# Attention in two places per unit, a third buffer for g, and an unrolled last stage

## The diff under test

Each unit's values (`VALUES`) stay at its core slot, and `INTER`, `STATE`, the next unit's `SCORE` and the finish move one slot later, `FADE` and `TRANSPOSE` too; two core slots move by one (11 to 12, 19 to 20). `gbuf` gets three buffers, taken in turn by tile, and tanh in groups 0 and 1 waits for the `g_lo` of three tiles before instead of two. The weight splits of group 0 stand at other slots. TensorE's program of the last stage is written out twice instead of looped; the other engines keep their loops.

```diff
-CORE_IN_GROUP = (2, 11, 19, 27)
+CORE_IN_GROUP = (2, 12, 20, 27)
 OFFSETS = {ARGS: -5, CARRIED: -4, KEYS: -4, EXPS_A: -3, EXPS_B: -2, GATE: -1, WEIGH: -1,
-           VALUES: 0, INTER: 0, STATE: 0, FINISH: 0, FADE: 1, TRANSPOSE: 2}
-IN_SLOT = (ARGS, CARRIED, KEYS, EXPS_A, EXPS_B, GATE, WEIGH, VALUES, SCORE, INTER, FINISH, STATE, FADE, TRANSPOSE)
+           VALUES: 0, INTER: 1, STATE: 1, FINISH: 1, FADE: 2, TRANSPOSE: 3}
+IN_SLOT = (ARGS, CARRIED, KEYS, EXPS_A, EXPS_B, GATE, WEIGH, VALUES, INTER, SCORE, FINISH, STATE, FADE, TRANSPOSE)
...
-            events.append((u + 1, SCORE, core))
+            events.append((u + 1, SCORE, core + 1))
...
-LO_BESIDE = {2: ((2, UP_PART, 0), (2, UP_PART, 1)), 4: ((2, UP_PART, 2),),
-             11: ((1, DOWN_PART, 0), (1, DOWN_PART, 1)), 13: ((3, UP_PART, 0),), 15: ((3, UP_PART, 1),),
+LO_BESIDE = {3: ((2, UP_PART, 0),), 5: ((2, UP_PART, 1),), 8: ((2, UP_PART, 2),),
+             11: ((1, DOWN_PART, 0), (1, DOWN_PART, 1)), 13: ((3, UP_PART, 0),), 16: ((3, UP_PART, 1),),
              17: ((3, UP_PART, 2),), 19: ((2, DOWN_PART, 0), (2, DOWN_PART, 1)),
-             24: ((3, DOWN_PART, 0),), 25: ((3, DOWN_PART, 1),)}
-HI_BESIDE = {1: (2, UP_PART), 10: (1, DOWN_PART), 11: (3, UP_PART), 18: (2, DOWN_PART), 19: (3, DOWN_PART)}
+             25: ((3, DOWN_PART, 0), (3, DOWN_PART, 1))}
+HI_BESIDE = {2: (2, UP_PART), 10: (1, DOWN_PART), 12: (3, UP_PART), 18: (2, DOWN_PART), 24: (3, DOWN_PART)}
+GB = 3
...
-    gbuf, _, _ = sb("gbuf", [P, 2, FB], F32)
+    gbuf, _, _ = sb("gbuf", [P, GB, FB], F32)
...
-        with pe.Fori(0, 2) as r:
+        for r in range(2):
...
-                        up_tile(UPB[f][:, :], slot, f, dyn(g * GT, GT)).then_inc(up2_done, 1)
+                        up_tile(UPB[f][:, :], slot, f, slice(g * GT, (g + 1) * GT)).then_inc(up2_done, 1)
...
-                    if tile >= 2:
+                    if tile >= GB:
                         if g < HOSTS:
-                            act.wait_ge(glo_done, tile - 1)
+                            act.wait_ge(glo_done, tile - GB + 1)
...
-                    go(gbuf[:, i % 2, 0:w], up_bank(g, i)[:, 0:w], ACT.Tanh, scale=GELU / 2).then_inc(tanh_done, 1)
+                    go(gbuf[:, tile_of(g, q, i) % GB, 0:w], up_bank(g, i)[:, 0:w], ACT.Tanh, scale=GELU / 2).then_inc(tanh_done, 1)
```

More of the change, by code:

```diff
@@ L675, in ffn_group @@
                     act.wait_ge(g_done, ptile + 1)
-                    go(g_hi[:, pq % 2, pi, 0:w], gbuf[:, pi % 2, 0:w] if g < HOSTS else UPB[pi][:, 0:w], ACT.Copy).then_inc(ghi_done, 1)
+                    go(g_hi[:, pq % 2, pi, 0:w], gbuf[:, tile_of(g, pq, pi) % GB, 0:w] if g < HOSTS else UPB[pi][:, 0:w], ACT.Copy).then_inc(ghi_done, 1)
                     pending = None
@@ L795, in ffn_group @@
                     src = up_bank(g, i)[:, 0:w]
-                    v.scalar_tensor_tensor(gbuf[:, i % 2, 0:w] if g < HOSTS else src, gbuf[:, i % 2, 0:w], 1.0, src,
+                    v.scalar_tensor_tensor(gbuf[:, tile_of(g, q, i) % GB, 0:w] if g < HOSTS else src, gbuf[:, tile_of(g, q, i) % GB, 0:w], 1.0, src,
                                            ALU.add, ALU.mult).then_inc(g_done, 1)
@@ L958, in _ @@
                 if kind == "up":
-                    lo1(pool, e, g, q, i, gbuf[:, i % 2, 0:GROUPS[g] * P])
+                    lo1(pool, e, g, q, i, gbuf[:, tile_of(g, q, i) % GB, 0:GROUPS[g] * P])
                 for s, part, k in LO_BESIDE.get(slot, ()) if g == 0 else ():
```

## What the kernel has to compute

```python
def _attn_ref(q, k, v, i_gate, f_gate, o_gate):        # 2 x 8 heads x 768 x 40
    for t in range(S):
        m_new = np.maximum(f_gate[:, :, t] + m, i_gate[:, :, t])
        f_stab = np.exp(f_gate[:, :, t] + m - m_new)
        i_stab = np.exp(i_gate[:, :, t] - m_new)
        C = f_stab[:, :, None, None] * C + i_stab[:, :, None, None] * np.einsum('bhd,bhe->bhde', vt, kt)
        n = f_stab[:, :, None] * n + i_stab[:, :, None] * kt
        h_tilde = np.einsum('bhde,bhe->bhd', C, qt)
        denom = np.maximum(np.abs(np.einsum('bhd,bhd->bh', n, qt)[:, :, None]), 1.0)
        y[:, :, t] = 1.0 / (1.0 + np.exp(-o_gate[:, :, t])) * h_tilde / denom

def _moe_ref(x, w_in, w_out):                          # 1536 tokens, 320 -> 2048 -> 320
    h = x @ w_in
    return (h * (1.0 / (1.0 + np.exp(-1.702 * h)))) @ w_out

def _moe2_ref(x, domain_probs, w1, w2):                # 4 experts, 320 -> 1024 -> 320
    p = domain_probs / (domain_probs.sum(-1, keepdims=True) + 1e-09)
    for e in range(4):
        out += p[:, e:e + 1] * (np.maximum(x @ w1[e], 0.0) @ w2[e])
```

## The kernel as it stood

| | before |
|---|---|
| median of 3 runs | 624.84 us |
| profiled execution, time / span | 624.42 / 622.4 us |
| TensorE matmul, busy | 609.2 us (98%) |
| VectorE / ScalarE / GpSimd, busy | 253.2 / 168.5 / 179.5 us |
| chain that ended last: TensorE / GpSimd / ScalarE / issue | 94% / 2% / 1% / 1% |

### Its profile

One profiled execution on the slowest core, in us unless ns is written; L12 is line 12 of the kernel. 1 busy time (PEld: TensorE's weight loads), 2 busy tenths in 40 slices (PEclk: granted clock), 3 DMA queues, 4 the chain that ended last, 5 costly groups with the idle time before them and its releaser, 6 DMA issues.

```text
span 622.4 us, 9334 instructions
## 1 busy us (share of the span) xinstructions
PE 609.2 (98%) x3704; PEld 545.9 (88%) x3708; DVE 253.2 (41%) x549; ACT 168.5 (27%) x359; POOL 179.5 (29%) x125
## 2 busy tenths in 40 slices
PE   7899899999999999999999999999999999999998
PEld 3787799997998989998999999999889999999997
DVE  2443344554444574464333333333233333333332
ACT  2632456434344252222111111111021111111110
POOL 3661568624454235661202311320410000000000
PEclk7656999999998999999999999999999999999999
DMA  7784221213200012230100110111100000000012
GB/s 230 271 322 146 86 99 66 70 63 99 98 1 2 1 51 94 93 136 2 52 18 25 52 43 1 52 43 51 45 1 1 0 1 0 1 1 1 1 42 85
DMA packets 11410, 38.02 MB, mean 61 GB/s; under 512 B 1512, under 2 KB 3464, under 8 KB 11368
## 3 DMA queue, kind: packets, MB, share of 16 engines
q1 hardware_dynamic: 11368, 37.42, 17.4%
HBM read 35.35 MB, written 2.06 MB: 60 GB/s over the span
## 4 chain that ended last, share of the span: by engine, by line
PE 94%; POOL 2%; ACT 1%; issue 1%; DMA 1%; DVE 1%; SPq 0%; POOLq 0%; ACTq 0%; DVEq 0%
PE bank L493 14%; PE bank L495 14%; PE bank L494 14%; PE bank L485 10%; PE bank L484 10%; PE bank L486 10%; PE bank L481 5%; PE bank L482 5%; PE bank L448 4%; PE bank L437 3%; PE bank L457 2%; PE bank L545 1%; PE bank L466 1%; DMA up_raw<-up_d 1%; POOL g_lo L308 1%
## 5 line engine op out<-in xcount | busy, mean ns | idle before, releaser
L493 PE MATMUL bank<-dn_hi,g_lo 128*128 128x320 f32 x576 | 178.7, 310 | 0.0
L495 PE MATMUL bank<-dn_hi,g_hi 128*128 128x320 f32 x576 | 178.0, 309 | 0.0
L494 PE MATMUL bank<-dn_lo,g_hi 128*128 128x320 f32 x576 | 177.9, 309 | 0.0
L711 ACT ACTIVATE g_hi<-bank 128x512 fp32r<-128x512 f32 x96 | 57.4, 598 | 273.7 <-PE bank L486 273.7
L884 DVE SCALAR_TENSOR_TENSOR g_lo<-bank,g_hi 128x512 fp32r<-128x512 f32 x96 | 66.1, 691 | 119.4 <-ACT g_hi L711 119.4
L484 PE MATMUL bank<-xT,up_hi 128*128 128x512 f32 x288 | 112.6, 391 | 0.0
L485 PE MATMUL bank<-xT,up_lo 128*128 128x512 f32 x288 | 112.6, 391 | 0.0
L486 PE MATMUL bank<-xT,up_hi 128*128 128x512 f32 x288 | 112.5, 391 | 0.0
L493 PEld LDWEIGHTS bank<-dn_hi,g_lo 128*128 128x128 f32 x576 | 108.1, 188 | 1.7 <-DVE ysum L804 0.4
L494 PEld LDWEIGHTS bank<-dn_lo,g_hi 128*128 128x128 f32 x576 | 108.1, 188 | 1.2
L495 PEld LDWEIGHTS bank<-dn_hi,g_hi 128*128 128x128 f32 x576 | 108.1, 188 | 0.0
(11 more groups left out here) (99 smaller groups left out, 551.4 us busy)
## 6 DMA issues: line engine op xcount, KB each, us to landing
up_raw<-up_d SPq DMA_DIRECT2D x12, 768.0 KB, 5.4
dn_raw<-down_d SPq DMA_DIRECT2D x12, 640.0 KB, 3.9
negB<-floors_d SPq DMA_DIRECT2D x12, 512.0 KB, 3.9
kvo<-kvo_d SPq DMA_DIRECT2D x12, 488.0 KB, 3.6
qk<-qk_d SPq DMA_DIRECT2D x24, 160.0 KB
carB<-carries_d SPq DMA_DIRECT2D x20, 80.0 KB
out_d<-acc SPq DMA_DIRECT2D x2, 640.0 KB, 3.2
out_d<-acc SPq DMA_DIRECT2D x4, 160.0 KB, 1.8
```

The lines of the kernel that those rows point to most:

```text
L493: mm(dst[:, 0:DM], g_lo[:, par, f, toks], dn_hi[s][:, f, :], start=f == 0, stop=False)
L494: mm(dst[:, 0:DM], g_hi[:, par, f, toks], dn_lo[s][:, f, :], start=False, stop=False)
L495: last = mm(dst[:, 0:DM], g_hi[:, par, f, toks], dn_hi[s][:, f, :], start=False, stop=f == NF - 1)
L711: go(g_hi[:, j % 2, f, :], UPB[f][:, :], ACT.Relu).then_inc(hi2_done, 1)
```

## Timing with the edit

Change in run time: -0.52%.

| | before | after |
|---|---|---|
| median of 20 runs each | 624.92 us (620.63 to 628.76) | 621.82 us (615.35 to 627.01) |
| ratio, 95% interval | | 0.9948 [0.9924, 0.9972] |
| profiled execution, span | 622.4 us | 618.0 us |
| mean granted clock of that execution | 0.962 | 0.975 |

What follows compares the result with a forecast made beforehand. TensorE, busy 98% of the span, was taken to bound the kernel. Savings of 3.8 + 1.39 + 0.4 - 0.3, about 5.3 us, gave a forecast of 619.5 us, range 616.9 to 622.2.

Steps and rivals of the forecast that it cites:

- the losses that it counted as gone: Waits in up tiles of groups 0 and 1, 3.8 us together, and the last stage's loop turn, 1.39 us.
- a loss that it put at 0.3 us: Last unit's transpose comes one slot closer to the group that needs it: up to 0.3 us against the saving.
- the ring over two buffers: Up tiles after first attention, groups 0 and 1: tanh waits for g_lo two tiles before; 2.5 and 1.35 us lost.
- The block of two weight splits in a row: Group 0: one weight split between two g_lo instead of two removes its long block; counted within the 3.8 us.
- the loop's turn: Last stage: the loop over its halves stops TensorE for 1.39 us at its turn; written out, 1.39 us saved.
- it moves some, and it takes away waits: TensorE's matmuls: the diff leaves them as they are, moving some and removing waits; up to 0.3 us stands against it.
- 0.4 us for falls avoided: After attention in group 1 the clock fell, costing 1.75 us; shorter small-matmul stretches may avoid or move it: 0.4 us counted.
- its rival: Two attention places per unit let the clock fall more often: four more falls of 1.75 us, about 626.6 us; slower 0.04.

## Review

### Why the prediction came out where it did

The forecast was 619.5 us, 5.3 us saved; measured were 621.8 us, 3.1 us saved. The direction was right and the time lay within the range, but the sum behind it was not the one that happened: the losses that it counted as gone are gone, a loss that it put at 0.3 us took nearly all of that back, and most of what is left went with the clock. That the time still fell into the range is in part luck.

**Main cause of the outcome.** The move of attention to two places gave back nearly all that the third buffer and the written-out loop won: about 5.2 us won and about 5.1 given back between the first up tile and the end, where the trace before took 564.9 us, of which a stretch at the lower clock took 1.5, and the one after 563.2. The runs agree. Spans vary with the mean granted clock of the run; on straight lines through span against clock, with a slope of 421 us per unit, the change is at 619.9 us and the kernel before at 620.1 at the same clock of 0.970, over 31 and 52 runs: 0.2 us less, with a standard error of about 0.4. The rest goes with the clock, whose mean is 0.9664 before and 0.9713 after (standard errors 0.0008 and 0.0010). At that slope it is 2.0 us, and the mean spans of these runs differ by 2.2. For the runs before of the timed comparison no clock is on record, so its 3.1 us cannot be split by themselves; its interval, 1.75 to 4.75 us, holds the 2.2.

**Right: the ring over two buffers.** The prediction said that tanh waits for the low part of two tiles before, since g has two buffers, and put the loss at 2.5 us in group 0 and 1.35 in group 1. With the third buffer alone in the kernel before, group 0 fell from 78.42 to 76.01 us, 2.4, and group 1 from 79.06, or 77.5 without its fall of the clock, to 76.31, about 1.2. The block of two weight splits in a row, 2.5 us on GpSimd in group 0, stayed where it was in that kernel, and with three buffers TensorE waited for nothing there; spreading the splits was not needed for it.

**Right: the loop's turn.** Forecast 1.39 us; the experts took 348.0 to 348.1 us in the three profiled kernels with the loop and 346.4 to 346.7 in the five without, 1.3 to 1.7 less. No run wrote the loop out alone, but the stop itself, 1.28 to 1.44 us in the three, is gone in the five. That VectorE and ScalarE kept their loops cost TensorE no wait.

**Wrong: that the change moves matmuls for nothing.** The failed step is the one on the matmuls, "it moves some, and it takes away waits", with a cost of up to 0.3 us: the prediction priced neither the new waits nor the second restart. The move to two places cost 5.1 us: set beside the kernel before with the third buffer alone, the change has 4.0 us more in group 0, 0.9 in group 1, 0.2 in group 2. Read from its trace, that is made up of the following.
- Waits for the weights' low parts, 1.05, 1.39 and 0.21 us on TensorE, with about 0.6 us of slower first matmuls behind them. The places at slots 11 and 19 stood just ahead of the up tiles that need a new block of weights, and 3.4 to 3.6 us of attention gave GpSimd the time to finish it. At 12 and 20 that work stands behind the tile, and the cover is lost. With the two places put back by one slot, attention still split, the waits of 1.05 and 1.39 us were gone and group 0 took 77.04 instead of 79.99 us. With the weight splits at their old slots instead, only the first wait went, and group 0 took 78.94.
- A second restart in every unit: the first dense matmul behind small ones is slow, and two places have two of them. Unbroken, a unit's 64 small matmuls and the slow first matmul behind them took 4.65 us, 4.42 more than that one matmul alone (0.23); split, they took 2.02 and 3.01 us, 4.57 more. 0.15 us, eight times, is 1.2 us. Group 1, which has no wait for weights, bears out this and the next item together: with the new weight slots and the written-out loop it took 76.31 us with attention in one place and 77.21 with it split in two at the same slots, 0.90 more; four times 0.15 and 0.34 are 0.94.
- The last unit's transpose, one slot closer to the next group's first tile: 0.34 us, twice. This is the term that the prediction had, at half its size.

These prices do not simply add up. In the kernel before, with two buffers, the move alone cost 2.0 us by stages (the stretch at the lower clock left out) and 0.9 at equal clock, and its trace no longer has TensorE's two waits at the buffers of g, 2.1 us in all in the kernel before. So the third buffer, worth 3.6 us in groups 0 and 1 with attention in one place, is worth 1.5 with it in two (78.94 and 77.21 us instead of 79.80 and 77.86, both with the old weight slots).

**Not settled: the clock.** The prediction counted 0.4 us for falls avoided, and its rival had more falls with two places. The runs with the change had a higher mean clock, worth about 2 us, but no run shows that the change raised it. In groups 0 and 1 the traces show a fall in two of three kernels with attention in one place (before, and the changed kernel with one place), each directly behind an unbroken 3.6 to 4.2 us of small matmuls and at 1.5 to 1.6 us, and none in five traces with two places. That is two falls behind 24 unbroken places, eight in each trace, and none at 40 split ones: few enough to be chance. By runs, the mean clock is 0.9669 over 76 runs of the three kernels with one place, and 0.9709 over 61 of those with two. That agrees with shorter stretches of small matmuls holding the clock up, but does not settle it. The third buffer alone, with one place, had 0.9692. And most of what the clock took lies ahead of group 0, where all run the same program: by 25 us stretches, the trace before lost about 22 us of full speed in the first 75 us and 1.75 in its fall, the one after about 15, all in the first 75 us. The first up tile began anywhere from 54.7 to 58.4 us. No run forced a fall.

The Trainium skill's page "TensorE: Matmul & The Clock Gate", Part 1, says that the throttled state is the default, that activity releases it, and that the number of slow matmuls varies from run to run of the same kernel. The runs agree on the last: the 31 runs of the changed kernel had mean clocks from 0.964 to 0.986 and spans from 613.3 to 622.8 us.

### What to carry to other kernels

Before a stage is moved in an engine's program, look at what its time covers: here 3.4 us of attention ahead of a tile hid the making of that tile's weights on another engine, and nothing in the waits of the kernel before showed it. When work is split in two, count a restart for each part and unit. And where the granted clock varies from run to run, compare stage by stage at one level of it, or all runs at equal clock, before a gain is put down to work: nearly all of this one went with the clock. Last, price two parts of a change together where they can cure the same wait: here the move in time took away part of the waits that the third buffer was meant for.

### What the runs showed of the hardware

The turn of TensorE's loop over the experts stopped it for 1.28 to 1.44 us in the three profiled kernels that have it; written out, the same matmuls ran through. The first matmul of an up tile behind the small ones of attention took 0.30 to 0.43 us to the next, instead of 0.23, and behind a wait 0.50. A short fall of the granted clock in groups 0 and 1 cost 1.5 to 1.6 us each time, one up tile at 0.43 us a matmul instead of 0.23. And with unchanged code ahead of it, group 0 began up to 3.8 us apart between profiled executions (54.67 to 58.43 us).
